# Forty words of unused space behind the constants in place of eleven, in a fused attention and expert kernel

**Profile.** How to read it: one execution, slowest core, us unless ns; L and a number is a source line. 1 busy time by engine, 2 the same in 40 slices (tenths; PEclk the granted TensorE clock), 3 DMA queues, 4 the chain that set the end, 5 groups by cost and what they waited for, 6 DMA issues and landing times.

```text
span 633.4 us, 10016 instructions
## 1 busy us (share of the span) xinstructions
PE 623.3 (98%) x3759; PEld 535.7 (85%) x3759; DVE 211.1 (33%) x367; ACT 161.1 (25%) x340; POOL 198.5 (31%) x203
## 2 busy tenths in 40 slices
PE   9999999998999999999999999999999999999997
PEld 6888778886888888888989989898989899898987
DVE  7556434337222432224313131222223121322212
ACT  6777322213222322122111111111111111111111
POOL 5798699488000000008700058200186000000000
PEclk9999999998999999999999999999999999999999
DMA  7786133123000000002300013100022000001011
GB/s 209 214 257 175 46 101 88 34 87 85 12 1 0 0 0 0 0 1 87 97 0 1 0 35 111 37 0 0 0 87 62 0 0 0 0 0 41 0 41 41
DMA packets 19896, 30.88 MB, mean 49 GB/s; under 512 B 3456, under 2 KB 12736, under 8 KB 19872
## 3 DMA queue, kind: packets, MB, share of 16 engines
q1 hardware_dynamic: 19840, 30.51, 16.5%
q10 hardware_dynamic: 32, 0.05, 0.0%
HBM read 28.43 MB, written 1.97 MB: 48 GB/s over the span
## 4 chain that ended last, share of the span: by engine, by line
PE 94%; DVE 2%; POOL 1%; DMA 1%; issue 1%; ACT 1%; SPq 1%; DVEq 0%; POOLq 0%; ACTq 0%
PE bank L621 48%; PE bank L719 9%; PE bank L718 9%; PE bank L717 9%; PE bank L661 4%; PE bank L667 4%; PE bank L664 3%; PE bank L487 2%; PE bank L532 1%; PE bank L518 1%; PE bank L475 1%; DMA qk_s<-qk 1%; PE bank L557 1%; PE bank L461 1%; PE bank L609 1%
## 5 line engine op out<-in xcount | busy, mean ns | idle before, releaser
L621 PE MATMUL bank<-xx,wab 128*128 (+1 forms) x960 | 236.6, 398 | 0.0
L621 PEld LDWEIGHTS bank<-xx,wab 128*128 128x128 f32 x960 | 180.3, 189 | 41.6 <-issue 0.2
L1027 DVE SCALAR_TENSOR_TENSOR act_l<-bank,act_h 128x512 fp32r<-128x512 f32 x96 | 66.3, 691 | 237.5 <-ACT act_h L839 237.5
L839 ACT ACTIVATE act_h<-bank 128x512 fp32r<-128x512 f32 x96 | 57.4, 598 | 283.2 <-PE bank L719 216.7
L324 POOL TENSOR_TENSOR wab<-raw,zeros 128x768 fp32r<-128x768 f32 (+2 forms) x32 | 41.1, 1284 | 195.0 <-PE bank L667 127.1
L621 PE MATMUL bank<-xx,ex 128*128 x384 | 92.6, 391 | 0.0
L621 PEld LDWEIGHTS bank<-xx,ex 128*128 128x128 f32 x384 | 70.9, 188 | 13.4
L987 DVE TENSOR_TENSOR prod<-prod,bank 128x512 f32<-128x512 f32 x36 | 24.7, 686 | 109.1 <-PE bank L621 109.1
L719 PE MATMUL bank<-ex,act_l 128*128 128x320 f32 x192 | 59.3, 309 | 0.0
L719 PE MATMUL bank<-wab,act_l 128*128 128x320 f32 x192 | 59.3, 309 | 0.0
L717 PE MATMUL bank<-wab,act_h 128*128 128x320 f32 x192 | 59.3, 309 | 0.0
(11 more groups left out here) (123 smaller groups left out, 642.5 us busy)
## 6 DMA issues: line engine op xcount, KB each, us to landing
raw<-w SPq DMA_DIRECT2D x16, 320.0 KB, 2.9
raw<-w SPq DMA_DIRECT2D x16, 256.0 KB, 2.5
nat_s<-nat SPq DMA_DIRECT2D x12, 324.0 KB, 6.7
qk_s<-qk SPq DMA_DIRECT2D x24, 160.0 KB
raw<-w SPq DMA_DIRECT2D x16, 128.0 KB, 2.7
tok<-o_gate SPq DMA_DIRECT2D x6, 320.0 KB, 6.9
raw<-w_out SPq DMA_DIRECT2D x6, 320.0 KB, 3.0
raw<-w_a SPq DMA_DIRECT2D x4, 384.0 KB, 3.7
```

Source lines behind the costliest of these rows:

```text
L621: last = nc.tensor.matmul(psum, a, b, start=start and i == 0, stop=stop and i == len(passes) - 1)
L839: nc.scalar.activation(act_h[:, f % 2, :], bank[f % 4][:, :], ACT.Relu).then_inc(hh_ready, 1)
L1027: nc.vector.scalar_tensor_tensor(act_l[:, f % 2, :], bank[f % 4][:, :], 0.0, act_h[:, f % 2, :].bitcast(F32), ALU.max, ALU.subtract).then_ ...
```

**Old kernel.**

| | us |
|---|---|
| median of 3 runs | 632.66 (632.23 to 635.35) |
| the profiled execution's own time | 635.21 |
| span of the profile | 633.4 |
| PE busy (matmuls) | 623.3 (98%) |
| DVE busy | 211.1 (33%) |
| POOL busy | 198.5 (31%) |
| ACT busy | 161.1 (25%) |
| up products with `wab` (L621, x960) | 236.6 busy |
| up products with `ex0` (L621, x384) | 92.6 busy |

**Computes.**

```python
for t in range(S):
    m_new = np.maximum(f_gate[:, :, t] + m, i_gate[:, :, t])
    f_stab = np.exp(f_gate[:, :, t] + m - m_new)
    i_stab = np.exp(i_gate[:, :, t] - m_new)
    m = m_new
    C = f_stab[:, :, None, None] * C + i_stab[:, :, None, None] * np.einsum('bhd,bhe->bhde', vt, kt)
    n = f_stab[:, :, None] * n + i_stab[:, :, None] * kt
    h_tilde = np.einsum('bhde,bhe->bhd', C, qt)
    nq = np.einsum('bhd,bhd->bh', n, qt)[:, :, None]
    y[:, :, t] = h_tilde / np.maximum(np.abs(nq), 1.0) / (1.0 + np.exp(-o_gate[:, :, t]))

x = (x @ w_a) * (x @ w_b) @ w_out            # 320 -> 1536 -> 320
p = domain_probs / (domain_probs.sum(-1, keepdims=True) + 1e-09)
for e in range(4):                            # 320 -> 1024 -> 320
    out += p[:, e:e + 1] * (np.maximum(x @ w1[e], 0.0) @ w2[e])
```

**Change tried.** The unused space behind the constants grows from 11 words to 40 words of each partition. The sizes from `prob` to the unused space are 192, 48, 4, 1088 and 44 bytes. With each rounded up to 32 bytes they take 192 + 64 + 32 + 1088 + 64 = 1440 bytes, which is 416 modulo 512; with 160 bytes in place of 44 they take 1536 bytes, which is 0 modulo 512. All the buffers below `prob`, and `xx` (36,864 bytes), `ex0` (40,960), `prod`, `act_h` and `act_l` (4,096 each), are multiples of 512 bytes. So before, `xx`, `ex0`, `act_h` and `act_l` began 96 bytes short of a multiple of 512 from the start of `wab`; now they begin at a multiple. The attention's buffers move up with them. No instruction is added, taken away or moved in its order.

```diff
--- before.py
+++ after.py
@@ -65,7 +65,7 @@
         prob_sum = sb("prob_sum", [P, STEPS], F32)
         zeros = sb("zeros", [P, 1], F32)
         cst = sb("cst", [P, 2 * P + 2 * H], F32)
-        sb("pad", [P, 11], F32)
+        sb("pad", [P, 40], F32)
```

**Estimate beforehand.** TensorE was taken to bound the kernel from about 80 us. Savings of 2.2 us (experts), 3.2 to 3.7 us (MLP up) and up to 1.7 us (MLP down) sum to 5.4 to 7.6; about 6.2 taken: 626.4 us, range 624.6 to 632.8.

**Outcome.** Faster: a run takes 1.1% less time than it did.

| | before | after |
|---|---|---|
| median of 6 runs, us | 635.38 (632.23 to 636.86) | 626.72 (626.40 to 627.95) |
| the profiled execution's own time, us | 635.21 | 626.42 |
| span of the profile, us | 633.4 | 624.6 |

The ratio of the times is 0.9888, with a 95% interval of 0.9863 to 0.9912, so the kernel became faster by 0.9% to 1.4%. The two medians of the table alone would give 0.9864, at the edge of that interval. Three more runs of the kernel before, taken beside those of the kernel after, stood at 635.42 to 636.86 us and moved its median up from 632.66 us.

What follows compares the result with a forecast made beforehand.

Steps and rivals of the forecast that it cites:

- only a shorter matmul helps: From 283 us TensorE has no idle time, so only shorter matmuls save time; the change moves buffers and adds no instruction.
- TensorE bounds the kernel from about 80 us: From about 80 us TensorE sets the time: the chain that ended last is 94% PE.
- every shortened matmul lies on the path: All matmuls made faster, in the expert blocks on `wab` and in the MLP, were taken to shorten the kernel's time.
- The experts on the lower buffer: Expert stage, weights in `wab`, 96 bytes off x: six blocks save 0.36 us each, 2.2 us.
- The experts on the upper buffer: Expert stage, weights in `ex0`, already congruent to x modulo 512 bytes: 32 up matmuls at the fast 7.28 us, no saving counted.
- The MLP: MLP stage, all on `wab`: 576 up matmuls save 3.2 to 3.7 us, 288 down matmuls up to 1.7 us.
- the experts' price: Saving per up matmul, 5.6 to 6.5 ns, from comparing `ex0` and `wab` in the expert stage, applied to the MLP.
- the down matmuls: MLP, 288 down matmuls at about 234 ns, `wout` and `act_h` 96 bytes off: save up to 1.7 us.
- The expected loss in the first stages: First stages: waits on other engines may keep a little, so about 6.2 us was taken from 5.4 to 7.6 us.
- The strongest other side: Absolute offset decides: `ex0` slows by six blocks of 0.36 us, `wab` stays, about 634.8 us; no chance of its own given.

**Why the prediction was right, and where it was mis-sized.**

The kernel became faster by 0.9% to 1.4%, the way that was forecast, and the forecast of 626.4 us stands beside a measured 626.72 us. **The main cause is the offset between stationary weights and moving operand in the matmuls of 512 columns: it went from 96 bytes to 0 modulo 512, and each such matmul became about 7 ns shorter, 234 to 227 ns.** It brought about 7.7 of the 8.8 us between the two traced executions; the rest is TensorE's clock after the first MLP block. With the weights at remainder 128 and the moving operand at remainder 32 modulo 512 bytes, 16 up matmuls of the MLP took 3.75 us; with both at 128 they take 3.63 us, with no other change in what PE does. The same x read with weights in the other buffer, `ex0`, which already had the remainder of x, took 7.28 us for 32 before and after. That second pair is the control: it rules out the place of x by itself. That the step which counts is 512 bytes, and not a smaller one, is not shown: at 512 columns only the offsets 0 and 96 bytes were traced.

**What bounds the kernel.** The prediction held that from 283 us on only a shorter matmul helps, since PE was never idle. This held: PE is busy for the whole of the two stretches of experts 1 and 3 in which 1.08 and 1.09 us were saved, but for the last stores of the output, and for all 122.15 us of the last two MLP blocks after. The prediction also held that TensorE bounds the kernel from about 80 us and that every shortened matmul lies on the path. That missed at one place, the passage from the first MLP block to the second: a chain over ScalarE and VectorE sets its length, 10.36 us before and 10.42 us after, and TensorE waits at its end. The 32 up matmuls that run beside it became about 0.25 us shorter, and the time gained nothing by it.

**The experts on the lower buffer, `wab` (experts 1 and 3).** Predicted were 6 blocks at 0.36 us, 2.2 us. Measured were 1.08 + 1.09 = 2.17 us. The experts on the upper buffer were to stay and stayed at 86.05 us.

**The MLP.** This term was too small. The prediction gave the MLP's up matmuls the experts' price of 5.6 to 6.5 ns, 3.2 to 3.7 us in all, and the down matmuls up to 1.7 us, 5.4 us together at the most. Measured was a fall from 234.4 to 226.9 ns for the up matmuls, 7.5 ns, and one from 5.62 to 5.44 us for a steady tile of 24. Over the three blocks the matmuls became shorter by about 5.9 us: 1.59 us in the first block, and 5.03 us from its end to the start of the experts, less 1.05 us of clock, plus 0.29 us by which PE's wait between the blocks grew. The step that was mis-sized is the price taken over from the experts. The 5.6 ns is 0.36 us over the 64 up matmuls of an expert block, and half of those stand in groups of 8 between 320-column matmuls, which gained only 4 ns each (1.87 to 1.84 us). The MLP has no such groups. Its own figure before, 234.4 ns against the 227.5 ns of the congruent buffer, would have given 6.9 ns. In the first block a tile gained 0.14 us and not 0.18 us (5.95 to 5.81 us, with three transposes in it).

**The clock.** The prediction had no term for it. After the first MLP block PE idles for about 3 us, and the granted clock falls to the 1.2 GHz level; the 24 matmuls that follow cost 2.97 us more than at full clock before and 1.92 us after. This is 1.05 us of the gain between the two profiled executions. In both the clock fell a little after 152.5 us, but TensorE came back to work at 151.79 us after and at 153.35 us before. It is not shown that the placement brings the 1.05 us: one execution of each kernel was traced, and when the clock returns may differ from run to run.

**The sum.** 2.17 us for the experts, about 5.9 us for the MLP and 1.05 us of clock, less 0.29 us of longer wait, make 8.8 us, which is the difference of the spans. The prediction took 6.2 us off. That it still landed 0.3 us from the time was luck. It subtracted from the 632.66 us of three runs, where the median of six is 635.38 us: between the medians the effect is 8.7 us, so an effect too small by 2.5 us and a start too low by 2.7 us cancelled. The traces do not settle why some executions of the kernel before take 632.2 to 632.7 us and others 635.3 to 636.9 us, since only one of the latter was traced. The 2.97 us that the low clock cost that one is about the distance between the two groups, but the clocks of the others are not on record, so this stays an argument. Of the six runs after, the two longest (627.78 and 627.95 us) had a mean granted clock of 0.997, no lower than the other four with 0.996 and 0.997.

**The expected loss in the first stages.** The prediction held back part of its sum because waits on other engines might keep some. Little was kept. In the attention PE's waits at L487 for `qk_s` and for `pr` grew by 0.1 to 0.2 us each, but by 82.5 us nothing of it was left (0.03 us saved). The wait between the first two MLP blocks grew from 2.89 to 3.18 us. It is set by the chain over ScalarE and VectorE that splits x again, and this is not made of matmuls.

**The strongest other side**, that the upper buffer's old absolute offset was the good one and that it would become slow by 0.36 us a block, did not come: its blocks take 28.68 us with weights and x at the remainder 128, as they did (28.67 to 28.69 us) with both at 32.

The Trainium skill, page "TensorE: Matmul & The Clock Gate", section "Back-to-back issue gap", gives the gap of an isolated matmul at full clock as N/2.4 + 2.5 ns, an estimate of 216 ns for 512 columns, and says that in a stream with weight loads the spacing is set by both operations. The traces are above the first figure, with 234.4 ns at the offset of 96 bytes and 226.9 ns congruent. Whether the weight loads make up the rest, as the second statement would have it, no run here shows: they were busy for 85% of the span beside TensorE's matmuls, and their own mean length was 189 ns before and 188 ns after. The same section has a sustained figure of about 131 ns for 512 columns; the float32r matmuls of this case stand far above it with 226 to 234 ns.

**What to carry to other kernels.**

Before reading one figure for a group of matmuls, look whether the trace has the same work on two buffers: here a few ns between two weight buffers, 7.48 against 7.28 us for 32 matmuls, told of a placement effect before anything was changed. Where TensorE has no idle time and streams 512 float32r columns against weights in another buffer, compare the two starting addresses modulo 512 bytes and try them equal; here 96 bytes of difference cost 7 ns of 234 ns, 3% of such a matmul, and other differences were not traced. Before subtracting a small gain from a median, look at how far the runs of the kernel before stand apart: here three runs spread by 3 us, half of the expected gain of 6.2 us.

**What the runs showed of the hardware.**

- The spacing of dense float32r matmuls of 512 columns depends on the offset between weights and moving operand: 233.8 to 234.4 ns at 96 bytes modulo 512, 226.3 to 227.5 ns at 0, all at a granted clock of 1.00. For the experts' down matmuls of 320 columns no such price is seen: 59.2 or 59.3 us busy for 192 at offsets of 0, 96, 256 and 352 bytes.
- The mean recorded length of a weight load does not show it: 189 ns before and 188 ns after for 960 loads. The mean length of the matmul does, 398 against 391 ns.
- Around an idle time of 2.89 us (before) and 3.18 us (after) of TensorE the granted clock went to about 0.50, and it came back sooner in the run whose idle time was the longer one. In that run TensorE had been back at work for about 0.8 us when the clock fell.
- Congruent float32r matmuls of 512 columns in groups of 8 between matmuls of 320 columns take 1.84 us, 230 ns each, against 227 ns among their own kind.
